# The gate-value product of a two-layer gated feed-forward kernel kept in the value's PSUM bank

## The edit

The buffer `hid` goes. The multiply writes its product over its own operand in `v_ps`; ScalarE's rounding and VectorE's subtraction read the product from there. Since the bank now holds the product until it has been subtracted, TensorE's wait ahead of the next value product is on the subtraction (`hlo_done`) instead of on the multiply (`hid_done`). The multiply's wait for the rounding of two steps before, which guarded the reuse of `hid`, is gone. The number of instructions of each kind stays.

```diff
-        hid = sb("hid", [P, 2, N])
...
-                nc.scalar.activation(h_hi[:, i % NH], hid[:, i % 2], ACT.Copy).then_inc(hhi_done, 1)
+                nc.scalar.activation(h_hi[:, i % NH], v_ps[:, 0:N], ACT.Copy).then_inc(hhi_done, 1)
...
                 dve.wait_ge(gated_done, i + 1 + later)
                 dve.wait_ge(val_done, i + 1 + later)
-                if i >= 2:
-                    dve.wait_ge(hhi_done, i - 1 + later)
-                nc.vector.tensor_tensor(hid[:, i % 2], v_ps[:, 0:N], gated[:, i % 2], ALU.mult)\
+                nc.vector.tensor_tensor(v_ps[:, 0:N], v_ps[:, 0:N], gated[:, i % 2], ALU.mult)\
                   .then_inc(hid_done, 1)
                 if n + 1 < NQ:
                     attention(n + 1, 3 * j + 1)
                 dve.wait_ge(hhi_done, i + 1 + later)
-                nc.vector.tensor_tensor(h_lo[:, i % NH], hid[:, i % 2], h_hi[:, i % NH].bitcast(F32),
+                nc.vector.tensor_tensor(h_lo[:, i % NH], v_ps[:, 0:N], h_hi[:, i % NH].bitcast(F32),
                                         ALU.subtract).then_inc(hlo_done, 1)
...
                 if i:
-                    pe.wait_ge(hid_done, i + later)
+                    pe.wait_ge(hlo_done, i + later)
                 up(n, j, 1, v_ps, ahead).then_inc(val_done, 1)
```

## The program it belongs to

```python
for t in range(S):
    cur = np.einsum('bhd,bhe->bhde', u[None] * kt, vt)
    y[:, :, t] = np.einsum('bhd,bhde->bhe', rt, state + cur)
    state = wt[:, :, :, None] * state + np.einsum('bhd,bhe->bhde', kt, vt)
...
rms = np.sqrt(np.mean(x * x, axis=-1, keepdims=True) + 1e-06)
xn = x / rms * rms_g
g = xn @ w_gate                      # layer 1, 384 -> 1536
silu = g * (1.0 / (1.0 + np.exp(-g)))
x = silu * (xn @ w_val) @ w_out      # 1536 -> 384
...
a = x @ w_a                          # layer 2, the same sizes
b = x @ w_b
return a * b @ w_out
```

## Where the time went without the edit

| what | value |
|---|---|
| median of the timed runs | 642.84 us |
| span of the profiled execution | 639.8 us |
| TensorE busy over the span | 576.8 us (90%) |
| VectorE busy | 367.6 us (57%) |
| ScalarE busy | 253.6 us (40%) |
| GpSimd busy | 143.0 us (22%) |
| TensorE busy from 66 to 340 us (layer 1 with attention) | 248.7 us of 274 |
| TensorE busy from 400 to 520 us (layer 2) | 120.0 us of 120 |
| TensorE's waits for `v_ps` to be free, 66 to 340 us | 7 waits, 15.2 us, the longest 3.2 us |
| median granted TensorE clock, by slices | 0.9 to 1.0 of full after the first 66 us |

### Profiler output for the unedited kernel

One profiled execution on the slowest core, in us unless ns is written; L12 is line 12 of the kernel. 1 busy time (PEld: TensorE's weight loads), 2 busy tenths in 40 slices (PEclk: granted clock), 3 DMA queues, 4 the chain that ended last, 5 costly groups with the idle time before them and its releaser, 6 DMA issues.

```text
span 639.8 us, 15341 instructions
## 1 busy us (share of the span) xinstructions
PE 576.8 (90%) x6368; PEld 552.1 (86%) x6368; DVE 367.6 (57%) x692; ACT 253.6 (40%) x601; POOL 143.0 (22%) x161
## 2 busy tenths in 40 slices
PE   4274889599979989997999999999999999999997
PEld 4253779599968979897889999999999999999997
DVE  5979958995599469938973467523232232323222
ACT  0272287227422832473265455423233232232322
POOL 6634517634054324425330000000000000000000
PEclk8578799899989998999999999999999999999999
DMA  9127118100500141022000550000000000000000
GB/s 275 54 60 248 52 51 225 62 31 4 157 24 10 26 135 31 3 58 102 3 3 8 228 217 1 1 2 23 4 1 26 1 26 0 0 25 0 26 1 25
DMA packets 16573, 35.60 MB, mean 56 GB/s; under 512 B 2048, under 2 KB 9792, under 8 KB 15744
## 3 DMA queue, kind: packets, MB, share of 16 engines
q1 hardware_dynamic: 16240, 34.15, 16.7%
q10 hardware_dynamic: 272, 0.57, 0.3%
HBM read 31.77 MB, written 2.36 MB: 53 GB/s over the span
## 4 chain that ended last, share of the span: by engine, by line
PE 73%; DVE 17%; ACT 5%; issue 3%; DVEq 0%; ACTq 0%
PE o_ps L909 8%; PE g_ps L909 8%; PE v_ps L909 7%; PE o_ps L910 7%; PE o_ps L911 7%; PE g_ps L910 7%; PE g_ps L911 7%; PE v_ps L910 7%; PE v_ps L911 7%; DVE arena L664 5%; PE a_ps L827 2%; DVE arena L761 2%; DVE x_lo L768 1%; DVE w_lo L317 1%; PE y_ps L877 1%
## 5 line engine op out<-in xcount | busy, mean ns | idle before, releaser
L788 DVE TENSOR_TENSOR hid<-v_ps,gated 128x256 f32<-128x256 f32 x144 | 61.1, 424 | 177.2 <-PE v_ps L911 134.0
L617 ACT ACTIVATE h_hi<-hid 128x256 fp32r<-128x256 f32 x144 | 60.2, 418 | 214.3 <-DVE hid L788 214.1
L909 PE MATMUL v_ps<-x_hi,w_hi 128*128 128x256 f32 x432 | 127.4, 295 | 15.2 <-DVE hid L788 15.2
L909 PE MATMUL o_ps<-h_hi,w_hi 128*128 128x256 f32 x432 | 127.3, 295 | 4.6 <-DVE h_lo L793 4.5
L909 PE MATMUL g_ps<-x_hi,w_hi 128*128 128x256 f32 x432 | 127.5, 295 | 2.1 <-ACT gated L608 1.1
L910 PE MATMUL o_ps<-h_lo,w_hi 128*128 128x256 f32 x432 | 123.7, 286 | 0.0
L911 PE MATMUL o_ps<-h_hi,w_lo 128*128 128x256 f32 x432 | 123.6, 286 | 0.0
L910 PE MATMUL g_ps<-x_lo,w_hi 128*128 128x256 f32 x432 | 123.4, 286 | 0.0
L911 PE MATMUL g_ps<-x_hi,w_lo 128*128 128x256 f32 x432 | 123.3, 285 | 0.0
L910 PE MATMUL v_ps<-x_lo,w_hi 128*128 128x256 f32 x432 | 123.0, 285 | 0.0
L911 PE MATMUL v_ps<-x_hi,w_lo 128*128 128x256 f32 x432 | 122.8, 284 | 0.0
(11 more groups left out here) (66 smaller groups left out, 732.0 us busy)
## 6 DMA issues: line engine op xcount, KB each, us to landing
x<-wts SPq DMA_DIRECT2D x18, 384.0 KB, 6.9
arena<-wts SPq DMA_DIRECT2D x6, 1152.0 KB, 12.3
arena<-r_s SPq DMA_DIRECT2D x12, 384.0 KB, 4.1
arena<-w_t SPq DMA_DIRECT2D x6, 448.0 KB, 5.2
arena<-r_t SPq DMA_DIRECT2D x12, 192.0 KB, 4.0
arena<-k_s SPq DMA_DIRECT2D x6, 384.0 KB, 5.3
arena<-v_s SPq DMA_DIRECT2D x6, 384.0 KB, 5.1
arena<-k_t SPq DMA_DIRECT2D x5, 448.0 KB, 3.8
```

Source lines behind the costliest of these rows:

```text
L617: nc.scalar.activation(h_hi[:, i % NH], hid[:, i % 2], ACT.Copy).then_inc(hhi_done, 1)
L788: nc.vector.tensor_tensor(hid[:, i % 2], v_ps[:, 0:N], gated[:, i % 2], ALU.mult)\
L909: nc.tensor.matmul(o, w_hi[w][:, f], hi, start=start, stop=False)
```

## A guess before measuring

The prediction took TensorE to bound the kernel where the change acts. Five blocks of layer 1 losing say 0.9 us each, 4.5 us in all, led to 647 us, between 642 and 653.

## On the chip

Change in run time: +0.4%.

The changed kernel takes 646.29 us in the median of 14 runs (643.99 to 648.76), the kernel before 643.45 us in 14 runs beside it (641.26 to 647.35). The ratio is 1.004 with a 95% interval of 1.0023 to 1.0058: slower by 2.8 us, a small loss that is clear of noise. The profiled execution took 647.63 us and its span is 645.8 us; the span of the profiled one before was 639.8. That pair differs by 6.0 us, twice the timed difference, because the one before was among its fastest runs and the one after among its slower ones; so the traces are read here for places and durations, and the timed medians for sizes.

A forecast was written before the change was run, and what follows sets the result against it.

The forecast's parts named there:

- the forecast's sum of delays: Layer 1 with attention woven in: each block loses say 0.9 us net, so five blocks lose 4.5 us.
- layer 2 costs nothing: Layer 2: TensorE never idles, and the subtraction ends before TensorE returns to the value bank, so waiting should cost nothing.
- two value products at a block's end start late: Layer 1, block's end: waiting for the subtraction delays one value product about 1.5 us, the next up to 1.4 us.
- the delays overlap: Block's end: the first delay is mostly inside the second, as the down product behind waited for the same subtraction anyway.
- the subtraction gets shorter from PSUM: Block's end: the subtraction takes about 0.42 us instead of 1.02, so each delay shrinks by some 0.6 us.
- the loss of a block: Layer 1 with attention: each of five blocks loses 0.6 to 1.4 us, say 0.9, after the shorter subtraction's return.
- the other steps give nothing: Steps away from the block's end have about a microsecond of room and should give nothing.
- The way to the other side: Attention's steps: shorter subtractions (7 us busy) shorten a VectorE-bound chain by about half that, bank waits staying small; 640 us.

## Looking back

### Why the prediction was right, and where its terms were off

The forecast was 647 us (642 to 653), and the kernel took 646.29. In the runs that the measurement compares it lost 2.8 us, where the forecast's sum of delays was 4.5 us. That the time came out 0.7 us from the forecast is in part luck: the forecast started from a median of three runs, 642.84 us, and the fourteen runs give 643.45.

**Main cause: TensorE may overwrite the value's bank only after the subtraction instead of after the multiply.** With this wait alone moved, and the product still in SBUF, the kernel took 649.0 us against 643.5, a loss of 5.5 us. With the product in PSUM as in the change, but a second value bank and the old early release, it took 639.8 us against the change's 646.3, although the pairing of two output tiles, which frees that bank, cost 0.8 us by itself. The change as made is the 5.5 us of the later release less 2.7 us that the product in PSUM returns. The return isn't a fixed sum: with the early release and paired tiles it was 4.6 us (644.4 with the product in SBUF, 639.8 in PSUM).

**That layer 2 costs nothing held but for one step.** From layer 2's second step to the end the changed kernel's trace stays 6.04 us behind, to 0.1 us. At that second step it lost 0.6 us, by the same mechanism as in layer 1: VectorE splits weights for 2.70 us ahead of the multiply, the subtraction ends at 411.60, and TensorE's value product starts at 411.66 behind it. Each of the three kernels with the later release that were run has this loss against the trace before (0.6 us), and neither of the two with paired tiles and the early release has it.

**That two value products at a block's end start late held, with the sizes forecast.** The forecast took 1.5 and up to 1.4 us of delay from the subtraction's end; with the later release alone, at the end of the third block, the two starts came 1.50 and 1.40 us later. It also said that the delays overlap. They do: the block lost 1.07 us in all. But the reason that it gave, that the down product behind had to wait for the same subtraction anyway, carries little. In the trace before, the down product behind the first of the two value products started at 242.06, 0.65 us after the subtraction's end, and didn't wait; the one behind the second waited 0.17 us. The second delay is mostly the first one carried along: between the two starts TensorE waited only 0.17 us (5.92 us from start to start before, 5.82 with the later release alone).

**That the subtraction gets shorter from PSUM held.** Forecast about 0.42 us; measured 424 ns in the mean (473 before), and 0.42 us at the very place where it had taken 1.02. Before the change it started there while a GpSimd product of SBUF tiles was running (239.13 to 241.12 us) and ended 0.29 us after it; in the changed kernel it ran in 0.42 us inside such a product. Over the traces 11 subtractions took over 0.6 us before, each started while GpSimd was at work, and none after. The Trainium skill, "SBUF — State Buffer", section "Who interferes with whom", says that a VectorE instruction with two SBUF inputs contends with a GpSimd instruction that reads SBUF, and one with at most one SBUF input, outside the modes that use two ports, does not. By that rule the subtraction was free to run beside GpSimd once an operand lay in PSUM, and the traces agree (11 and 0).

**The term that was mis-sized is the loss of a block.** The forecast had 0.6 to 1.4 us, 0.9 as its middle, and five blocks. With all of the timed loss put on five blocks it is 2.8 / 5 = 0.57 us each: 1.1 of delay (5.5 / 5) less 0.55 of return (2.7 / 5). The return was about the 0.6 forecast. The delay's upper figure, 1.4, was too high: with the later release alone the trace loses 1.0 to 1.1 us at each of the first four ends of blocks and 0.6 at the fifth. Even the 0.57 holds more than the ends of blocks, as 0.6 us in the fifth block and 0.6 at the start of layer 2 lie elsewhere; without them an estimate is (2.8 - 1.2) / 5 = 0.3 us for an end. These figures by place are of single pairs of traces. The kernel before with paired tiles, its release not moved, fell 0.6 and 1.5 us behind the trace before around the third and the fourth end of a block.

**That the other steps give nothing missed.** At the sixth step of the fifth block TensorE waits 0.91 us for the subtraction in the changed kernel (at 342.89 us), where the trace before has no wait, and the step costs 0.6 us. Again each of the three kernels with the later release loses 0.6 us there, and neither of the two with paired tiles and the early release does. In layer 1's first block there are new waits for the bank of 1.01 and 0.74 us as well. Steps ahead of the block's end changed too, because VectorE's and GpSimd's instructions now meet at other moments: the attention's 48-partition products rose from 595 to 630 ns in the mean, one of the three Newton products (VectorE's steps to the norm's reciprocal root) fell from 1070 to 704. What these shifts cost can't be told from scatter by single traces.

**The way to the other side that the forecast named was real, and hidden.** It had the shorter subtractions bring the time to 640 us if the waits for the bank stayed small. With a second value bank they did stay small (13.2 us), and the kernel took 639.8 us, 4.6 us under the same kernel with paired tiles and the product in SBUF. That half of the subtractions' 7 us comes back, as it said, isn't shown: the rounding got shorter too.

What stays open: how the return splits between the subtraction, freed from GpSimd, and ScalarE's rounding, 34 ns shorter for each of 144. No run separates them. Open too is how much of the later release's 5.5 us is idle time and how much is matmuls at the lower clock behind it: for the same matmuls TensorE was busy 576.8 us before and 581.5 with the later release alone, but also 582.7 with paired tiles and nothing else changed.

### What to carry to other kernels

When a result is kept in the PSUM bank that the next matmuls need, count the bank as held until the last reader, and look in the trace for work that lies between first and last reader in the engines' programs: here the hold cost 5.5 us of 643.5 in a kernel whose TensorE is 90% busy. Reading from PSUM can itself be the faster choice for VectorE where GpSimd works on SBUF, so the two effects are to be priced apart; with a second bank the same idea won 3.8 us over the kernel before. Don't price a wait by its length: with one piece of VectorE's work in each block moved behind the subtraction, the waits for the bank fell by 7.0 us and the time by about 0.7 us, within the uncertainty, while waits ahead of the gate products grew by 3.4 us.

### What the runs showed of the hardware

- VectorE's subtraction of 128x256 float32 takes 424 ns in the mean with one operand in PSUM, and from 60 to 345 us none took over 0.46 us beside GpSimd's work. With both in SBUF it takes 425 ns in the mean from 400 to 640 us, where GpSimd is idle, and up to 2.34 us (at 71.37 us of the trace before) where GpSimd's products run; all 11 that took over 0.6 us started while GpSimd was running an instruction.
- VectorE's multiply that writes over its own operand in PSUM takes 435 ns, against 424 when it writes to SBUF.
- ScalarE's rounding copy of 128x256 takes 384 ns from PSUM and 418 ns from SBUF. The Trainium skill, "VectorE: DVE Perf Modes", section "The TRN2 errata — SBUF-src ops pay a fixed extra latency per instruction", has a fixed term of 224 cycles for ScalarE from SBUF and 172 from PSUM, at ScalarE's 1.2 GHz. An estimate from that page is a difference of 52 / 1.2 = 43 ns. By that rule the direction agrees, and the measured difference is 34 ns. The same table gives VectorE 62 cycles more from PSUM than from SBUF, 62 / 0.96 = 65 ns as an estimate; the trace disagrees for this subtraction, which takes 424 ns from PSUM and 425 from SBUF when undisturbed.
- The granted clock of TensorE fell to 0.50 of full, the level of 1.2 GHz, behind some waits and not behind others. In the trace before TensorE was idle for 3.21 us and ran at 0.50 from 239.9 to 245.9 us; in the changed kernel it was idle for 2.44 us and ran at 1.00 from 241.5 to 245.0, and then, after 3.36 us of idle time, at 1.00 to 249.5 and at 0.50 from 250 to 253. The nine matmuls of a product take 1.08 us from start to start of the next at the higher level and 1.92 at the lower.
